# First expert of a fused attention and mixture-of-experts kernel: weight loads held back behind the token gather, and other counts of unused TensorE products

### Which function is being tuned?

```python
attn_out = _attn_ref(r, k, v, w, u)      # decayed linear attention, (4, 8, 768, 48)
x = attn_out.transpose(0, 2, 1, 3).reshape(3072, 384)
# _moe_ref: 8 experts, each takes exactly 384 tokens, greedily by descending logit
logits = x @ w_gate                      # (3072, 8)
for e in range(8):
    mask = assigned == e
    h = np.maximum(x[mask] @ w1[e], 0.0) # w1[e] is (384, 1024)
    out[mask] = h @ w2[e]                # w2[e] is (1024, 384)
# _moe2_ref, on every token
return ((x @ w_a) * (x @ w_b)) @ w_out   # (384, 1536), (384, 1536), (1536, 384)
```

### What was edited?

The seventh weight piece of the first expert, and with it all that follow in the queue, is not issued before blocks 0 and 1 of the gathered tokens have landed. The unused products before the turns of the three blocks are 14, 4 and 1, where they were 12, 2 and 2.

```diff
+        FILL_TURNS = [14, 4, 1]
...
                 for n in range(CHUNKS):
                     k, ahead = (n, STAGES) if m else (ORDER_0[n], FIRST_STAGES)
                     sp.wait_ge(w_split, 1 + m * CHUNKS + max(n - ahead + 1, 0))
+                    if m == 0 and n == FIRST_STAGES:
+                        for t in range(CT - 1):
+                            sp.wait_ge(xg_landed[t], 16)
...
                 for t in range(CT):
                     if m == 0 and t:
-                        keep_busy(2)
+                        keep_busy(FILL_TURNS[t])
                     pe.wait_ge(xg_landed[t], m * 16 + 16)
...
             pe.wait_ge(raw_lo, RAW_PIECES)
-            keep_busy(12)
+            keep_busy(FILL_TURNS[0])
             turn_tokens(0)
```

### Where does the old version spend its time?

One profiled execution on the slowest core, in us unless ns is written; L12 is line 12 of the kernel. 1 busy time (PEld: TensorE's weight loads), 2 busy tenths in 40 slices (PEclk: granted clock), 3 DMA queues, 4 the chain that ended last, 5 costly groups with the idle time before them and its releaser, 6 DMA issues.

```text
span 856.6 us, 17839 instructions
## 1 busy us (share of the span) xinstructions
PE 834.4 (97%) x7144; PEld 797.6 (93%) x7144; DVE 480.3 (56%) x1297; ACT 232.8 (27%) x500; POOL 306.9 (36%) x320
## 2 busy tenths in 40 slices
PE   8999996699999999999999999999999999999997
PEld 6999995599999999999999999999999999999997
DVE  7676668666655565556655665566556422641321
ACT  2333330232321232223222232223222322322222
POOL 5588872120381038102810282027202820381001
PEclk9999997599999999999999999999999999999999
DMA  9999950400230023002300240014001400230000
GB/s 170 225 220 234 219 135 31 156 20 1 75 102 28 1 74 104 28 1 67 110 29 1 63 114 29 1 53 124 29 1 50 127 28 1 72 105 28 1 1 28
DMA packets 102209, 61.71 MB, mean 72 GB/s; under 512 B 79344, under 2 KB 92144, under 8 KB 102128
## 3 DMA queue, kind: packets, MB, share of 16 engines
q1 hardware_dynamic: 94976, 46.43, 21.6%
q0 software_dynamic: 3072, 9.44, 3.5%
q10 hardware_dynamic: 4080, 4.72, 1.6%
HBM read 51.13 MB, written 9.44 MB: 71 GB/s over the span
## 4 chain that ended last, share of the span: by engine, by line
PE 95%; DVE 2%; DMA 1%; issue 1%; POOL 1%; ACT 0%; POOLq 0%; DVEq 0%; ACTq 0%
PE bank L1722 43%; PE bank L1813 17%; PE bank L1780 12%; PE bank L1493 3%; PE bank L1515 3%; PE bank L1793 2%; PE bank L1504 2%; PE bank L1471 2%; PE bank L1758 1%; PE bank L1481 1%; PE bank L1542 1%; PE bank L1527 1%; PE bank L1711 1%; PE bank L1797 1%; PE bank L1553 1%; PE bank L1567 1%
## 5 line engine op out<-in xcount | busy, mean ns | idle before, releaser
L1722 PE MATMUL bank<-act,w_all 128*128 128x384 f32 x1584 | 294.4, 337 | 0.0
L1722 PEld LDWEIGHTS bank<-act,w_all 128*128 128x128 f32 x1584 | 274.5, 188 | 0.0
L631 POOL TENSOR_TENSOR w<-wst,w 128x384 fp32r<-128x384 f32 (+1 forms) x100 | 134.4, 1349 | 362.8 <-ACT w L1410 356.5
L1813 PE MATMUL bank<-w_all,gs 128*128 128x384 f32 x855 | 167.3, 339 | 0.0
L1813 PEld LDWEIGHTS bank<-w_all,gs 128*128 128x128 f32 x855 | 148.3, 188 | 0.2 <-DVE gs L1263 0.2
L1254 DVE TENSOR_TENSOR bank<-ga,bank 128x384 f32<-128x384 f32 x95 | 54.8, 577 | 107.3 <-PE bank L1722 93.2
L1780 PE MATMUL bank<-hs,w 128*128 128x384 f32 x576 | 112.0, 339 | 0.0
L1780 PEld LDWEIGHTS bank<-hs,w 128*128 128x128 f32 x576 | 99.4, 189 | 0.0
L1722 PE MATMUL bank<-act,w 128*128 128x384 f32 x504 | 98.9, 339 | 0.0
L1440 ACT ACTIVATE gs<-bank 128x384 fp32r<-128x384 f32 x95 | 46.8, 492 | 171.5 <-DVE bank L1254 161.0
L1431 ACT ACTIVATE ga<-bank 128x384 f32<-128x384 f32 x96 | 47.2, 492 | 154.1 <-PE bank L1722 132.9
(11 more groups left out here) (250 smaller groups left out, 973.2 us busy)
## 6 DMA issues: line engine op xcount, KB each, us to landing
wst<-in_moe_w SPq DMA_DIRECT2D x48, 256.0 KB, 3.4
wst<-in_moe_w SPq DMA_DIRECT2D x58, 192.0 KB, 2.4
kt<-in_k SPq DMA_DIRECT2D x24, 192.0 KB, 4.3
rt<-in_r SPq DMA_DIRECT2D x24, 192.0 KB, 4.6
vt<-in_v SPq DMA_DIRECT2D x24, 192.0 KB, 4.9
x_rows<-xs ACTq DMA_DIRECT2D x24, 192.0 KB, 3.5
raw<-in_moe_w_a SPq DMA_DIRECT2D x6, 384.0 KB, 6.5
raw<-in_moe_w_b SPq DMA_DIRECT2D x6, 384.0 KB, 5.1
```

Source lines behind the costliest of these rows:

```text
L631: pool.tensor_tensor(lo, src, hi.bitcast(F32), ALU.subtract).then_inc(w_split, 1)
L1722: last = pe.matmul(dst, wt(a), mv(b), start=(n == 0 and (a, b) == (0, 0)), stop=(n == len(pairs) - 1 and (a, b) == (1, 0)))
L1813: last = pe.matmul(acc[t][:, 0:D], gs[:, a, t * P:t * P + P], wo2[:, b, c, :], start=(c == 0 and (a, b) == (0, 0)), stop=(c == FFC - 1 and ...
```

### How long did it take before?

| what | value |
|---|---|
| time, median of 3 | 857.12 us |
| profiled execution | 858.88 us |
| its span | 856.6 us |
| TensorE (PE) busy | 834.4 us, 97% of the span |
| VectorE (DVE) busy | 480.3 us, 56% |
| ScalarE (ACT) busy | 232.8 us, 27% |
| GpSimd (POOL) busy | 306.9 us, 36% |
| chain that ended last, PE's share | 95% |

### Did it help?

The edit hardly moved the run time (-0.46%).

With the change the kernel takes 853.58 us (median of 6 runs, 853.37 to 854.43), beside 857.4 us (median of 6 runs, 856.12 to 859.33) for the kernel before on the same chip. The ratio is 0.9954, with a 95% interval of 0.9941 to 0.9967: 0.46% faster.

The account below looks back on a forecast made before the run. The prediction took the arrival of gathered token blocks as the bound, then TensorE. Earlier tokens (1.8 us) and the clock (2 us), limited a little by the third block's split, gave about 3.5 us: 853.7 us, range 852.4 to 856.1 us.

Parts of the forecast that it names:

- The first term, earlier tokens: Before the first hidden product: block 2's gather needs 2.0 us less, so its turn starts about 1.8 us earlier, kept throughout.
- The second term, the clock: In the first hidden product: with less idle time the clock may stay up, taking about 2 us instead of 4.04 us.
- the split of the third block: Before the first hidden product: splitting the third token block limits the gain a little, leaving about 3.5 us.
- idle time going from 2.5 us to about 1 us: TensorE's waits around the block turns: about 1 us left instead of 2.5 us, so the clock may stay at 2.4 GHz.
- the two added products before block 0: Before block 0's turn: two more unused products, 0.42 us each at 1.2 GHz, end before 162.1 us in formerly idle time.
- The danger named in the prediction: At the hidden products: gathers no faster, clock falls, late pieces stall about 2 us: 859.0 us; slower by over 0.2%: 0.06.

### Why was the prediction right?

**The main cause.** The change makes the kernel 3.8 us faster (857.4 to 853.58 us, ratio 0.9954), because weight pieces that nobody needs yet no longer share the DMA engines with the gathered tokens. It has two parts: the hold, which keeps back the seventh and later weight pieces until blocks 0 and 1 of the tokens have landed, and the new counts of unused products. The hold alone, with the old counts, took 853.45 us, so the counts bring nothing beside it that is clear of noise. With the hold the gather of block 2 takes 3.0 us instead of 5.1 us, and the DMA engines are 58% busy meanwhile instead of 98%. Whether the transfers met in the DMA engines or behind them, in HBM, no run separates.

**The first term, earlier tokens, was right in size.** The prediction took 1.8 us, from a gather of 5.1 us that would fall to the 3.1 us of the other experts. The measured one is the gather of block 2, which fell to 3.0 us, and the block is turned 1.96 us earlier, counted from the start of the unused products. With the hold and no unused products at all, which leaves the tokens early but the clock low until late in the first hidden product, the kernel took 855.6 us, 1.8 us less than before.

**The second term, the clock, was right as well, and the less certain of the two.** The prediction gave it about 2 us. In the profile of before, the clock fell from 2.4 to 1.2 GHz at about 164 us, in the wait for block 1, and was back at about 171 us; in the profile after, it stayed at 2.4 GHz from about 160.6 us on. The first hidden product (the expert's first useful one) took 2.26 us instead of 4.04 us, 1.78 us less. Under the hold, the kernel without any unused products took 2.1 us more than the one with only those before block 0 (855.6 against 853.46 us). In it TensorE waited 5.47 us for block 0, and the clock, at 1.2 GHz before, was still there when the first hidden product began. The page "TensorE: Matmul & The Clock Gate" of the Trainium skill says, in "What's actually happening", that the low clock is the default and that activity releases it. The trace agrees with that: at the same place the clock is at 1.2 GHz without the unused products and at 2.4 GHz with them.

**The sum was closer than its parts.** The two terms give 3.8 us, which is what was measured. The prediction took 0.3 us off for the split of the third block, and no such limit shows: in the profile after, TensorE goes from the turn of block 2 into the first hidden product without a wait. It was also counted from 857.12 us, while the kernel before came out at 857.4 us beside the change. The two deviations cancel, so that 853.7 us lies within 0.12 us of 853.58 us is partly luck.

**Where the reasoning was loose.** The prediction tied the clock to idle time going from 2.5 us to about 1 us in all. The runs show no such sharp bound. With the old counts and the hold, 1.40 us of waits kept it. With the new counts and no hold, 2.19 us of waits before the three turns kept it too in the profiled execution, where the kernel before lost it with 2.53 us; the time was 855.86 us, where I had expected 857.4 us. So a part of what the clock is worth could be had by unused products alone, and the two halves of the change overlap: apart they bring 3.6 and 1.2 us, together 3.8 us. The prediction also put the two added products before block 0 into idle time. With the hold they end after that block has landed: it is turned at 161.05 us, where with the hold and the old counts it was at 160.68 us. No cost of that shows, since block 2 comes last.

**Nothing was given back.** From the second hidden product to the end both profiles take the same (685.7 us before, 685.8 us after), as TensorE bounds all that follows. The danger named in the prediction, held pieces that come too late, did not arise, but it is near: held 1 us longer, until all three blocks had landed, they made ScalarE wait 0.17 us, and the time was 853.64 us. Held for block 0 alone, the kernel took 854.79 us, as block 2 was turned 0.63 us later. Holding for two blocks and for three comes to the same; one is too few.

**What is left.** Issuing the three gathers takes GpSimd 3.91 us after the change, 0.87 us more than when VectorE does the same splits in short instructions. With these splits moved out of the way, the kernel took 852.92 us, 0.7 us less than the change.

### What carries over to other kernels?

When small, urgent transfers meet bulk prefetch on the DMA engines, hold the bulk until the urgent ones have landed, and look for the time at which the bulk is first needed: here it could be issued 4 us later (162.63 instead of 158.47 us) without a wait, and one more us of holding used the slack up. Where TensorE waits in a stretch in which its clock can fall, an earlier arrival can pay twice, once for itself (1.96 us here) and once for the clock (1.78 us). Products that keep the clock are only worth their place where the data can't come sooner: under the hold those before block 0 were worth about 2 us and those between the blocks nothing, and without the hold too many of them ended after the landings. Under GpSimd's gathers, keep VectorE's products of two SBUF operands short, or elsewhere.

### What did the hardware show that I had not expected?

**An issue on GpSimd is lengthened by one VectorE instruction.** Same work, same time, on VectorE in instructions of 0.69 and 0.55 us: issues of 1.49, 1.47 and 0.95 us. In instructions of 128 columns: 1.14, 0.95 and 0.95 us. With 0.63, 0.26 and 0.17 us of a split left as an issue began, it took 1.47, 1.09 and 1.00 us. The page "SBUF — State Buffer" of the Trainium skill says that VectorE and GpSimd share a pair of ports as an exclusive lock, which whoever starts first holds for the whole instruction, and that a VectorE operation with two SBUF inputs takes it only against a GpSimd operation that reads SBUF (section "SBUF: two separate sides"). The long issues agree with such a wait for VectorE. The other direction doesn't show: with no hold and the new counts, a split that began 0.02 us after an issue of 0.95 us took 0.70 us, hardly more than the usual 0.69 us. And an issue that began 0.03 us behind a split took 0.95 us all the same. So the lock is an explanation that fits most of the issues, and not shown by itself. The first issue takes 1.14 us with VectorE idle too, 0.19 us more than the others; what that is was not tried.

**The clock does not rise at the same time in the same work.** The unused products began at 155.3 us in most profiles; the granted clock reached 2.4 GHz at about 160.6 us in the change and at about 158.4 us in the kernel with the splits moved. The executions of the kernel before lie between 855.25 and 860.99 us, while five runs of the hold alone lie within 0.3 us. The fastest executions of the kernel before, 855.25 to 855.71 us, have a mean clock over the span of 0.987 and 0.988, like those of the changed kernel; the many from 857.0 to 857.9 us have 0.983 to 0.986. It seems that the kernel before kept the clock in some executions and lost it in others, and that a part of the gain is an end to that; only its slow case was profiled. Why the rise moves, these runs don't tell.
